# Sliding-window mixing and two feed-forward layers in fp32: how the first two tiles are mixed and turned

## The edit

The first tile's seven products are shared: VectorE makes those of taps 6, 5, 3, 2 and 1, GpSimd those of taps 4 and 0 from its own copy of these weights. The first two tiles' normalized weights lie in PSUM. The second tile's mixing makes seven products and six sums on VectorE, each product in PSUM, and TensorE turns the finished tile once, after chunk 12 of the first tile; its instruction there waits for the last sum. The last 64 columns are turned as blocks of 64, not 128. TensorE's first ten matmuls are those of chunks 0 and 1, interleaved and with a wait each; in the first half layer a chunk's down comes ahead of the next up. Two rounding steps of ScalarE move behind the first chunk, slots of later steps move a little, and at the very end one copy goes from VectorE to ScalarE.

```diff
-    SUM_STEPS = SOFTMAX_STEPS + K
+    SUM_STEPS = SOFTMAX_STEPS + K - 2
...
+        first_probs = hidden[1][:, 0:J * H * K].rearrange("p (q k) -> p q k", k=K)
+        second_product = sums[FIRST][:, 0:J * D].rearrange("p (j d) -> p j d", d=D)
+        second_probs = sums[FIRST][:, J * D:J * D + J * H * K].rearrange("p (q k) -> p q k", k=K)
+        pool_product = [area[:, 0:J * D].rearrange("p (j d) -> p j d", d=D) for area in (areas, curves)]
...
+        VECTOR_ROWS, POOL_ROWS = (6, 5, 3, 2, 1), (4, 0)
+        RING = (product, mixed, result)
...
             Half(FIRST, Tile(0, 0), 0, 0, direct=True, sums=SECOND, new_weights=True,
-                 attention=attend(TILE1, SOFTMAX[2:], (1, 1, 2, 2)) + attend(TILE1, PRODUCTS[:5], range(3, 8)),
-                 turn=TILE1, turn_products=tuple(zip((5, 6, 7), PRODUCTS)),
-                 splits=((0, 1, 2), (1, 1, 3), (3, 2, 0), (4, 2, 1), (5, 2, 2), (6, 2, 3), (7, 3, 0))),
+                 attention=attend(TILE1, SOFTMAX[2:], (0, 0, 0, 0))
+                 + attend(TILE1, MIXING[:8], (2, 3, 4, 4, 5, 6, 7, 7)),
+                 splits=((0, 1, 0), (0, 1, 1), (1, 1, 2), (2, 1, 3), (3, 2, 0), (4, 2, 1), (5, 2, 2), (6, 2, 3),
+                         (7, 3, 0))),
             Half(FIRST, Tile(0, 0), HC, HC, direct=True, sums=SECOND, new_weights=True,
-                 turn=TILE1, turn_at=(4, 5), turn_products=tuple(zip((0, 1, 2, 3), PRODUCTS[3:])),
-                 attention=attend(TILE1, PRODUCTS[5:], (0, 1)) + attend(TILE2, SOFTMAX, (2, 3, 6, 6, 7, 7), exp=5),
-                 splits=((0, 3, 1), (1, 3, 2), (2, 3, 3), (4, 4, 0), (5, 4, 1), (6, 4, 2), (7, 4, 3))),
+                 turn=TILE1, turn_at=(5, 5), sum_at=4,
+                 attention=attend(TILE1, MIXING[8:], range(5)) + attend(TILE2, SOFTMAX, (5, 5, 7, 7, 7, 7), exp=6),
+                 splits=((0, 3, 1), (1, 3, 2), (2, 3, 3), (6, 4, 0), (7, 4, 1))),
...
-            pool.wait_ge(att_step, steps_before(1))
+            pool.wait_ge(att_step, 5)
+            nc.gpsimd.tensor_tensor(pool_probs[:, :, :], probs[:, :, 0:5:4],
+                                    inverse[:, :].unsqueeze(2).to_broadcast([P, J * H, 2]),
+                                    ALU.mult).then_inc(pool_probs_ready, 1)
+            pool.wait_ge(pool_probs_ready, 1)
+            for i, k in enumerate(POOL_ROWS):
...
+                nc.gpsimd.tensor_tensor(heads(pool_product[i]), heads(x_win[0][:, k:k + J, :]),
+                                        pool_probs[:, :, k // 4:k // 4 + 1].to_broadcast([P, J * H, G]),
+                                        ALU.mult).then_inc(pool_product_ready, 1)
...
+            def up_first(ph):
+                pe.wait_ge(x_hi_ready, 1)
+                up_pass(ph, 0, 0)
+                pe.wait_ge(first_lo, 1)
+                up_pass(ph, 0, 1)
+                up_pass(ph, 1, 0)
...
+            def turn(s, source, first, final):
+                for part, rows in enumerate((P, TAIL)):
                     for j in range(J):
...
+                        last = nc.tensor.matmul(SUM_BANKS[s][part][0:rows, j * P:(j + 1) * P],
+                                                source[:, j, part * P:part * P + rows], identity[:, :],
+                                                is_transpose=True, start=first and j == 0, stop=final and j == J - 1)
...
+            def turn_mixed(s):
+                pe.wait_ge(att_step, steps_before(s + 1))
+                turn(s, mixed, True, True)
...
-            for step in range(SOFTMAX_STEPS, SUM_STEPS):
-                turn_product(0, step)
+            turn_vector_product(0)
+            turn_vector_product(1)
+            turn_pool_product(0)
+            turn_vector_product(2)
+            turn_vector_product(3)
+            turn_pool_product(1)
+            turn_vector_product(4)
...
+                weights = (first_probs, second_probs)[s] if s < 2 else probs
+                term = second_product if s == 1 else product
```

More of the change, by code:

```diff
@@ L92, in mixing_and_mlps @@
         in_tail = [[sb(f"in_tail{m}{b}", [P, TOK], FP32R) for b in range(2)] for m in range(2)]
-        curve = [sb(f"curve{i}", [P, TOK]) for i in range(2)]
+        curves = sb("curves", [P, 2 * TOK])
+        curve = [curves[:, i * TOK:(i + 1) * TOK] for i in range(2)]
         act_full = [sb(f"act_full{i}", [P, TOK]) for i in range(2)]
@@ L101, in mixing_and_mlps @@
         cross = sb("cross", [TAIL, TOK])
-        tail_area = sb("tail_area", [P, TOK])
+        areas = sb("areas", [P, 2 * TOK])
+        tail_area, end_main = areas[:, 0:TOK], areas[:, TOK:2 * TOK]
         tail_sum = tail_area[0:TAIL, :]
-        end_main = sb("end_main", [P, TOK])
         result = sb("result", [P, J, D])
@@ L115, in mixing_and_mlps @@
         hidden = [ctx.enter_context(nc.psum_tensor(f"hidden{i}", [P, TOK], FP32)) for i in range(4)]
-        sum_main = [ctx.enter_context(nc.psum_tensor(f"sum_main{m}", [P, TOK], FP32)) for m in range(2)]
-        sum_tail = [ctx.enter_context(nc.psum_tensor(f"sum_tail{m}", [P, TOK], FP32)) for m in range(2)]
+        sums = [ctx.enter_context(nc.psum_tensor(f"sums{m}", [P, 2 * TOK], FP32)) for m in range(2)]
+        sum_main = [sums[m][:, 0:TOK] for m in range(2)]
+        sum_tail = [sums[m][:, TOK:2 * TOK] for m in range(2)]
+        first_probs = hidden[1][:, 0:J * H * K].rearrange("p (q k) -> p q k", k=K)
+        second_product = sums[FIRST][:, 0:J * D].rearrange("p (j d) -> p j d", d=D)
+        second_probs = sums[FIRST][:, J * D:J * D + J * H * K].rearrange("p (q k) -> p q k", k=K)
+        pool_product = [area[:, 0:J * D].rearrange("p (j d) -> p j d", d=D) for area in (areas, curves)]
+        pool_probs = curves[:, J * D:J * D + J * H * 2].rearrange("p (q k) -> p q k", k=2)
         rows_loaded = [sem(f"rows_loaded{b}") for b in range(2)]
@@ L141, in mixing_and_mlps @@
         product_turned = sem("product_turned")
+        pool_probs_ready = sem("pool_probs_ready")
+        pool_product_ready = sem("pool_product_ready")
         exp_ready = sem("exp_ready")
@@ L171, in mixing_and_mlps, with __init__ @@
         SOFTMAX, MIXING = range(SOFTMAX_STEPS), range(SOFTMAX_STEPS, ATT_STEPS)
-        assert ATT_STEPS == 19
+        assert ATT_STEPS == 19 and K == 7
         class Tile:
-            def __init__(self, row, parity, summed=False):
-                self.s, self.row, self.parity, self.summed = row * 2 + parity, row, parity, summed
+            def __init__(self, row, parity):
+                self.s, self.row, self.parity = row * 2 + parity, row, parity
+                self.summed = self.s == 0
         def steps_before(s):
[L181 to L186, removed]
+            return s * ATT_STEPS - min(s, 1) * (ATT_STEPS - SUM_STEPS)
+        VECTOR_ROWS, POOL_ROWS = (6, 5, 3, 2, 1), (4, 0)
+        RING = (product, mixed, result)
         SUM_BANKS = ((hidden[2], hidden[3]), (sum_main[FIRST], sum_tail[FIRST]))
@@ L209, in __init__ @@
                          mid=None, end=None, splits=(), new_weights=False, sums=None, mid_sums=FIRST,
-                         turn_products=(), chunks=HC, direct=False):
+                         sum_at=None, mid_lag=None, chunks=HC, direct=False):
                 self.kind, self.s, self.parity, self.first, self.n0 = kind, tile.s, tile.parity, first, n0
@@ L214, in __init__ @@
                 self.attention, self.flip, self.flip_at = attention, flip, flip_at
-                self.turn, self.turn_at, self.turn_products = turn, turn_at, turn_products
+                self.turn, self.turn_at, self.sum_at = turn, turn_at, sum_at
+                self.mid_lag = kind if mid_lag is None else mid_lag
                 self.mid, self.end, self.splits, self.new_weights = mid, end, splits, new_weights
@@ L242, in body @@
                      + (attend(soft, SOFTMAX[:4], (3, 4, 6, 7), exp=5) if softens else [])),
-                Half(SECOND, now, HC, n0 + 3 * HC, mid=ahead, turn=mixed if mixes else None, turn_at=(2, 3),
+                Half(SECOND, now, HC, n0 + 3 * HC, mid=ahead, mid_lag=1 if mixes else 0,
+                     turn=mixed if mixes else None, turn_at=(2, 3),
                      attention=(attend(soft, SOFTMAX[4:], (0, 0)) if softens else []) + mixing(soft, 0, (1, 2))),
             ]
-        TILE1, TILE2, TILE3 = Tile(0, 1, summed=True), Tile(1, 0), Tile(1, 1)
+        TILE1, TILE2, TILE3 = Tile(0, 1), Tile(1, 0), Tile(1, 1)
@@ L265, in mixing_and_mlps @@
-                 splits=((0, 6, 2), (1, 6, 3), (2, 7, 0), (3, 7, 1), (4, 7, 2), (5, 7, 3))),
+                 attention=attend(TILE2, MIXING[5:], range(8)),
+                 splits=((0, 6, 0), (1, 6, 1), (2, 6, 2), (3, 6, 3), (4, 7, 0), (5, 7, 1), (6, 7, 2), (7, 7, 3))),
             Half(FIRST, TILE1, HC, 4 * HC, flip=TILE2, flip_at=1,
-                 attention=attend(TILE2, MIXING[12:], (0,)) + attend(TILE3, SOFTMAX[:2], (3, 4), exp=5)),
-            Half(SECOND, Tile(0, 0), HC, 5 * HC, new_weights=True, mid=TILE1, turn=TILE2, turn_at=(3, 4),
```

(124 more changed lines are left out.)

24 lines of the change are left out of this document (10 added, 14 removed).

## The program it belongs to

```python
# x (2, 4096, 192), weight_gen (2, 4096, 8 heads, 7 taps)
w = exp(weight_gen - max(weight_gen, axis=-1))
w = w / (sum(w, axis=-1) + 1e-9)
x_pad = concatenate([zeros(6 rows), x], axis=1)
mix[s, h, g] = sum over k of w[s, h, k] * x_pad[s + k, h, g]      # 8 heads of 24 columns
h = mix.reshape(8192, 192) @ moe_w_in                             # (192, 2048)
g = where(h >= 1, h, where(h <= -1, 0, (h + 1) ** 2 / 4))
y = g @ moe_w_out                                                 # (2048, 192)
h = y @ moe2_w_in
out = (h - tanh(h)) @ moe2_w_out
```

## Baseline

| | |
|---|---|
| median of 3 runs | 1191.73 us (1191.68 to 1192.13) |
| profiled execution: time, span | 1191.71 us, 1189.9 us |
| granted TensorE clock | 1.00 |
| TensorE matmul busy | 1181.5 us (99%), 5262 instructions |
| VectorE busy | 954.9 us (80%) |
| ScalarE busy | 804.2 us (68%) |
| GpSimd busy | 42.3 us (4%) |
| 0 to 13.25 us | TensorE 11.34, VectorE 9.12, ScalarE 3.66, GpSimd 4.18 us busy |
| 13.25 to 22.11 us | TensorE 7.46, VectorE 6.08, ScalarE 8.28, GpSimd 7.86 us busy |
| 22.11 to 40 us | TensorE 17.89, VectorE 17.89, ScalarE 14.55, GpSimd 7.80 us busy |
| 40 to 60 us | TensorE 19.68, VectorE 14.23, ScalarE 16.28, GpSimd 7.45 us busy |
| 60 to 1181 us | TensorE 1119.74, VectorE 905.04 us busy |

### Its profile

One profiled execution on the slowest core, in us unless ns is written; L12 is line 12 of the kernel. 1 busy time (PEld: TensorE's weight loads), 2 busy tenths in 40 slices (PEclk: granted clock), 3 DMA queues, 4 the chain that ended last, 5 costly groups with the idle time before them and its releaser, 6 DMA issues.

```text
span 1189.9 us, 15626 instructions
## 1 busy us (share of the span) xinstructions
PE 1181.5 (99%) x5262; PEld 978.1 (82%) x5262; DVE 954.9 (80%) x1459; ACT 804.2 (68%) x1427; POOL 42.3 (4%) x42
## 2 busy tenths in 40 slices
PE   8999999999999999999999999999999999999998
PEld 7888888888888888888888888888888888888887
DVE  7898797977889787797877878778797888967565
ACT  6877767667676676766767666676666767667654
POOL 5341000000000000000000000000000000000000
PEclk9999999999999999999999999999999999999999
DMA  7311002011020200102011020110201100010001
GB/s 234 115 47 22 30 6 59 1 25 39 12 54 1 37 28 14 51 4 62 1 18 47 6 59 1 22 42 10 55 1 27 38 13 15 2 27 11 4 1 27
DMA packets 112420, 37.73 MB, mean 32 GB/s; under 512 B 101338, under 2 KB 107990, under 8 KB 112340
## 3 DMA queue, kind: packets, MB, share of 16 engines
q1 hardware_dynamic: 112196, 36.54, 12.8%
q10 hardware_dynamic: 144, 0.20, 0.0%
HBM read 24.89 MB, written 6.29 MB: 26 GB/s over the span
## 4 chain that ended last, share of the span: by engine, by line
PE 94%; DVE 4%; ACT 2%; issue 1%; POOL 0%; DVEq 0%; POOLq 0%; ACTq 0%
PE hidden L446 46%; PE sum_tail L481 9%; PE sum_main L477 9%; PE sum_main L480 9%; PE sum_main L476 9%; PE sum_tail L478 9%; DVE act_lo L804 1%; DVE act_full L821 1%; PE hidden L490 1%; ACT act_hi L618 0%; PE hidden L534 0%; DVE act_full L839 0%; ACT curve L629 0%; PE sum_main L490 0%; PE sum_tail L490 0%
## 5 line engine op out<-in xcount | busy, mean ns | idle before, releaser
L804 DVE TENSOR_TENSOR act_lo<-act_full,act_hi 128x512 fp32r<-128x512 f32 x496 | 343.2, 692 | 159.9 <-ACT act_hi L618 156.6
L618 ACT ACTIVATE act_hi<-act_full 128x512 fp32r<-128x512 f32 x496 | 312.9, 631 | 217.3 <-DVE act_full L821 199.0
L627 ACT ACTIVATE curve<-hidden 128x512 f32<-128x512 f32 x256 | 152.4, 595 | 92.5 <-PE hidden L446 91.5
L821 DVE TENSOR_TENSOR act_full<-hidden,curve 128x512 f32<-128x512 f32 x256 | 175.5, 685 | 47.9 <-ACT curve L629 43.0
L446 PE MATMUL hidden<-in_hi,up_hi 128*128 128x512 f32 x512 | 200.1, 391 | 2.5 <-DVE act_lo L804 1.2
L446 PE MATMUL hidden<-in_tail,up_tail_hi 128*128 128x512 f32 x512 | 199.5, 390 | 0.8 <-DVE in_tail L752 0.8
L446 PE MATMUL hidden<-in_lo,up_hi 128*128 128x512 f32 x512 | 199.3, 389 | 0.0
L446 PE MATMUL hidden<-in_hi,up_lo 128*128 128x512 f32 x512 | 199.2, 389 | 0.0
L446 PE MATMUL hidden<-in_tail,up_tail_lo 128*128 128x512 f32 x512 | 199.2, 389 | 0.0
L481 PE MATMUL sum_tail<-act_lo,down_tail 128*128 128x512 f32 x511 | 198.8, 389 | 0.0
L477 PE MATMUL sum_main<-act_hi,down_lo 128*128 128x512 f32 x511 | 198.8, 389 | 0.0
(11 more groups left out here) (102 smaller groups left out, 1010.8 us busy)
## 6 DMA issues: line engine op xcount, KB each, us to landing
x_win<-in_x SPq DMA_DIRECT2D x14, 960.0 KB
out<-raw_up SPq DMA_DIRECT2D x360, 16.0 KB, 1.5
in_lo<-result SPq DMA_DIRECT2D x224, 16.0 KB, 1.8
raw_down<-in_moe_w_out SPq DMA_DIRECT2D x8, 384.0 KB, 4.7
raw_up<-in_moe_w_in SPq DMA_DIRECT2D x8, 256.0 KB, 3.3
raw_up_tail<-in_moe_w_in SPq DMA_DIRECT2D x16, 128.0 KB, 4.3
logits<-in_weight_gen SPq DMA_DIRECT2D x16, 112.0 KB, 2.1
end_main<-result SPq DMA_DIRECT2D x112, 16.0 KB, 1.8
```

The source lines that it names most:

```text
L618: nc.scalar.activation(act_hi[q % 4][:, :], ph.act(q)[:, :], ACT.Copy).then_inc(act_hi_ready, 1)
L627: nc.scalar.activation(c[:, :], h[:, :], ACT.Relu, bias=0.5, scale=0.5).then_inc(curve_ready, 1)
L804: nc.vector.tensor_tensor(act_lo[q % 4][:, :], ph.act(q)[:, :], act_hi[q % 4][:, :].bitcast(FP32), ALU.subtract).then_inc(act_lo_ready, 1)
L821: nc.vector.tensor_tensor(act_full[q % 2][:, :], h[:, :], c[:, :], ALU.subtract).then_inc(act_ready, 1)
```

## Timing with the edit

New time over old: 0.998, so close to no change.

The changed kernel takes 1189.93 us (median of 20 runs, 1188.48 to 1190.35); the kernel before takes 1191.86 us beside it (20 runs, 1191.68 to 1192.62). The ratio is 0.998, with a 95% interval of 0.9973 to 0.9986, so the change makes the kernel faster by between 0.14% and 0.27%. The 20 runs fall in two groups with nothing between: eight from 1188.48 to 1188.96 us and twelve from 1189.83 to 1190.35 us. The profiled execution, 1190.09 us with a span of 1188.3 us, is of the upper group.

What follows compares the result with a forecast made beforehand. TensorE was taken as the bound, busy 1119.7 of 1121 us from 60 to 1181 us. Terms 0.5 + 1.2 + 5.4 - 4.0 + 0.3 + 0.2 = 3.6 us gave 1188.1 us; predicted 1188.0 us, range 1184.8 to 1190.6.

Steps and rivals of the forecast that it cites:

- The first tile starts the layer 0.5 us earlier: First tile's start: VectorE ends products about 1.7 us earlier, but TensorE still turns seven at almost 0.8 us; credit 0.5 us.
- Interleaved first matmuls and a shorter ScalarE queue ahead of the first activation bring the first down forward by 1.2 us: Start of the first layer: interleaving and fewer ScalarE steps before the first activation bring the first down 1.2 us forward.
- 5.4 us of turns go, 4.0 us of waiting come: Second tile: one turn replaces seven, saving 5.4 us of TensorE work; waiting for VectorE's last sum near 43 us costs 4.0.
- PSUM operands keep VectorE at 0.9 us beside GpSimd: Mixing products on VectorE: weights in PSUM keep 0.9 us, where SBUF weights took 1.87 us beside GpSimd.
- the strongest way to the other side: Second tile: PSUM operands don't free VectorE from GpSimd, half of 13 steps take 1.87 us, last sum 6 us later, near 1194 us.
- 0.3 us for a gap before the second tile, 0.2 us at the end: Two small gains: a 0.3 us gap before the second tile goes, and the kernel's end gives 0.2 us.

## Review

### Why the prediction was near in time and wrong in part of what made it

**Main cause.** The change takes 5.3 us of turning off TensorE (seven turns of 0.88 us, less one of 0.85 us), and little of it arrives at the end. VectorE now has 13 mixing steps instead of seven for the second tile, and TensorE stands still for 4.1 us on its account: 1.4 us in small waits ahead of the turn and 2.7 us at the turn, for the last sum. Behind this longest wait TensorE's clock falls from 2.4 to 1.2 GHz, which takes another 1.6 us in the profiled execution. With VectorE's six sums cut to eight of 192 columns the kernel took 1186.00 us, and with TensorE kept busy in the wait by 24 idle transposes (of the identity, their result read by nobody) 1188.51 us, against 1189.93 us for the change as it is and 1191.86 us for the kernel before. Two small moves outside the opening give 1.2 to 1.4 us of what is left of the gain.

The time was forecast at 1188.0 us, in a range of 1184.8 to 1190.6 us; it is 1189.93 us. The sum of the forecast gave a gain of 3.6 us; the gain is 1.93 us or 0.16%. By the medians the outcome is in the class "within 0.2%", which had 0.17, and not in "faster by more", which had 0.77, though the interval of 0.14% to 0.27% has the border inside it.

- *The first tile starts the layer 0.5 us earlier.* It starts 0.07 us later (13.32 against 13.25 us). The forecast named the right limit, that TensorE must still turn seven products one after the other, but gave a turn with 64 columns in its second part too little time, almost 0.8 us. The turns follow each other every 0.87 us with blocks of 64 columns as with blocks of 128, and the first of them starts 0.17 us later than before (6.70 against 6.53 us), as the last does (12.04 against 11.87 us). VectorE ended its products at about 11.0 us, 0.7 us earlier than before and not 1.7 us, as it began 0.19 us later and waited 0.82 us for a load; GpSimd's product took 1.50 us, not 1.9. Neither mattered, since TensorE turned from 6.70 to 13.1 us without a pause that they could have shortened.
- *Interleaved first matmuls and a shorter ScalarE queue ahead of the first activation bring the first down forward by 1.2 us.* The size was near: the first down started at 18.95 us, where the kernel before resumed, with the same work done, at 19.95 us, so 1.0 us. The reason was another. The first three lines are the kernel before, the fourth the changed one:

```profile
18.08 0.59 ACT L618 ACTIVATE act_hi<-hidden 128x512 fp32r<-128x512 f32 x1
...
19.13 0.68 DVE L804 TENSOR_TENSOR act_lo<-hidden,act_hi 128x512 fp32r<-128x512 f32 x1
...
19.95 0.47 PE L446 MATMUL hidden<-in_hi,up_hi 128*128 128x512 f32 x1 [1.17 <-DVE act_lo L804]
```
```profile
18.23 0.58 ACT L699 ACTIVATE act_hi<-hidden 128x512 fp32r<-128x512 f32 x1
```

  The rounded part of the first activation was ready at 18.81 us, and before at 18.67 us: not earlier. But before, the next up came first and waited for the remainder, until 19.81 us; now the down comes first, and its first matmuls need the rounded part alone. As far as the traces show, the order made this gain; no run takes the parts of it apart.
- *5.4 us of turns go, 4.0 us of waiting come.* 5.3 and 4.1 us. By chunk 12, ahead of the turn, the lead should have been 1.0 us and seven turns of 0.88 us, 7.2 us, and was 5.83 us, so 1.4 us went into small waits for the remainders of the activations; then came the wait at the turn, from about 40.86 to 43.62 us. The forecast had all 4.0 us at the turn: it had TensorE there near 39 us, which came at 40.86 us, and the last sum near 43 us, which ended at 43.6 us. These two terms, the largest, held in size, and VectorE as the cause held too.
- *PSUM operands keep VectorE at 0.9 us beside GpSimd.* They do. The groups by form of the changed kernel, from 19 to 62 us (mean ns in the second number behind the bar):

```profile
L814 DVE TENSOR_TENSOR sums<-x_win,sums 128x768 f32<-128x768 f32 x6 | 5.8, 958 | 0.1
L819 DVE TENSOR_TENSOR mixed<-mixed,sums 128x768 f32<-128x768 f32 x6 | 5.7, 945 | 0.0
L814 DVE TENSOR_TENSOR mixed<-x_win,probs 128x768 f32<-128x768 f32 x1 | 2.0, 1991 | 0.0
...
L814 DVE TENSOR_TENSOR mixed<-x_win,sums 128x768 f32<-128x768 f32 x1 | 0.9, 946 | 0.0
```

  All thirteen steps of the second tile, which take one input from PSUM, lie near 0.95 us, though GpSimd subtracts beside several of them (from 23.95 to 25.25 us beside the sum of 24.17 us, for one); the one product with both inputs in SBUF, which started 0.12 us behind a GpSimd subtraction, took 1.99 us. The Trainium skill, in "SBUF — State Buffer", section "Who interferes with whom", states that an instruction of VectorE with two SBUF inputs contends with a GpSimd instruction that reads SBUF, and one with at most one SBUF input, outside the 2-port modes, does not. The trace agrees: 958, 945 and 946 ns against 1991 ns. So the strongest way to the other side, in which such steps take 1.87 us and the time is near 1194 us, did not come. No run here moves the weights back to SBUF.
- *The step that failed: the sum of the forecast ended at the wait and had no term for the clock.* A wait of TensorE was priced at its length. In the profiled execution the granted clock was 0.59 in the 4.09 us behind it, and the lead fell from 2.24 us at chunk 13 to 0.63 us at chunk 14, by 1.6 us. With 24 idle transposes in the wait, the clock stayed at 1.00, nothing was delayed, and the time was 1188.51 us. With the turn one chunk later, the wait moved to the second tile's first chunk, and the fall came behind that one (0.55 for 3.81 us). The Trainium skill, in "TensorE: Matmul & The Clock Gate", section "What's actually happening", says that the throttled clock is the default and activity releases it; these three traces agree as far as they go, with idle times of 2.6 and 2.85 us ahead of a fall and none with the filler.
- *Not in the forecast: two slots outside the opening.* Making the third tile's parts one chunk earlier, and in the last tile VectorE's steps between the two layers one chunk earlier, took away one stall each, at 128 and at 1144 us. Put back together, in the kernel with the idle transposes in the wait, they cost 1.39 us (1189.90 against 1188.51 us). They are in the whole diff, though not in the part printed ahead, as a changed slot and a changed lag, and were passed over as slots that "move a little". Of the 1.74 us of lead that the last chunk has, and the 1.6 us by which the span shrank in the trace, 0.53 us are left from the whole opening at chunk 24 and 1.2 us come from these two.
- *0.3 us for a gap before the second tile, 0.2 us at the end.* The gap of 0.6 us at the second tile's first chunk is gone, but the wait before the first tile's second layer grew by as much (1.2 us against 0.6 us): nothing in sum. From the last chunk's start to the end of the span, before took 11.55 us and after 11.69 us: the copy moved to ScalarE gave nothing.

In short: 1.0 + 5.3 - 4.1 - 1.6 = 0.6 us (0.63 us at chunk 14 and 0.53 us at chunk 24 in the traces), then 1.2 us from the two slots and -0.14 us at the end, which is the 1.6 us between the spans. The missed gain of the slots hid most of the missed loss by the clock. That was luck: without the two slots the time would be some 1191.3 us (an estimate, 1189.93 + 1.39 us), above the stated range.

What stays open: why the clock's fall costs its full price in twelve of 20 executions and not in eight. The times of the eight (1188.5 to 1189.0 us) are those with the idle transposes, and the mean granted clock of each whole execution points the same way: it is 0.999 or 1.000 in all eight, and 0.998 in ten of the twelve and 0.999 in two. 4.09 us at 0.59 would lower this mean to 0.9986. But only an execution of the upper group was profiled, so that the fall was missing or shorter in the eight is likely and not shown.

### What to carry to other kernels

Work taken off the engine that sets the end counts only as far as the other engines can follow: before crediting it, add up, chunk by chunk, when the producer of the next operand will be done, and if the consumer's instruction sits in an ordered queue ahead of work that is ready, charge the whole queue for its wait. Where the waiting engine is TensorE, charge the clock behind it too (here behind waits of 2.6 and 2.85 us, not behind 1.17 or 1.35 us), and consider filling the wait with harmless transposes, which here was free and gave back 1.4 us. And read every small slot that a diff moves: two of them gave more here (1.2 to 1.4 us) than what was left of the reworked opening (0.53 us).

### What the runs showed of the hardware

The granted clock fell behind a wait of only 2.6 us, ahead of which TensorE had been busy for 21.4 of 21.9 us, and the fall cost 1.6 us, more than half of the wait itself. It seems that this is not so in every execution: the same kernel's runs stand in two groups, their medians 1.4 us apart.

Transposes kept the clock up: the 24 in the wait left it at 1.00. In the opening, where TensorE has nothing but transposes, the first 22 took 4.96 us (0.225 us each), the same instruction in the wait 0.115 us, and the product turns behind the first 22 about 0.109 us per block (eight blocks in 0.87 us). Half the pace would fit 1.2 GHz and a rise under transposes alone, but the view gives a granted clock of 1.00 for both stretches, so this is not shown.

A turned block of 64 columns cost TensorE as much as one of 128: eight blocks, four of each kind, every 0.87 us, as eight blocks of 128 did before.
